# Two scaled scans ahead of a transpose in VectorE's order: a recurrence with matrix state on one core

### Which function is being tuned?

```python
# r, k, v, w, a, b: (4, 8, 768, 40), float32
for t in range(S):
    y[:, :, t] = einsum('bhd,bhde->bhe', rt, state)
    Sa = einsum('bhde,bhe->bhd', state, at)
    state = state * wt[:, :, None, :] - einsum('bhd,bhe->bhde', Sa, bt) \
            + einsum('bhd,bhe->bhde', vt, kt)
x = y as (3072, 320)
x = (1 / (1 + exp(-(x @ w_gate))) * (x @ w_val)) @ w_out
out = max(x @ w1, x @ w2, x @ w3) @ w_out2
```

### What was edited?

It takes ("scan", 1) from behind the low products and puts it directly behind ("scan", 0). VectorE then runs in a turn: plain scans, scaled scans, the transpose of the solve's block (even turns), mask of `gr`, scaling of a, k and b. Before, the scaled scans stood behind the transpose and the mask. The other engines skip the scan entries, so their order stays. LEAD_IN is unchanged.

```diff
     ("vt", 0), ("vt", 1), ("kb", 0),
-    ("t1", 0), ("t1", 1), ("scan", 0), ("labc", 0), ("labc", 1), ("lab", 0),
+    ("t1", 0), ("t1", 1), ("scan", 0), ("scan", 1), ("labc", 0), ("labc", 1), ("lab", 0),
     ("gr", 0),
-    ("low", 0), ("low", 1), ("scan", 1),
+    ("low", 0), ("low", 1),
     ("vt", 2), ("vt", 3),
     ("t2", 0), ("t2", 1), ("scale_a", 0),
```

### What does the profiler show before the change?

The page is one execution under the profiler, slowest core; times in us unless marked ns, Lnnn a source line. Parts: engine busy times, 40 slices in busy tenths (PEclk is TensorE's granted clock), DMA queues, the critical chain, the costliest instruction groups (busy, mean ns, idle before and its releaser), DMA issues. The chain is left out here.

```text
span 1111.9 us, 25069 instructions
## 1 busy us (share of the span) xinstructions
PE 999.0 (90%) x10832; PEld 867.2 (78%) x10832; DVE 490.5 (44%) x652; ACT 347.4 (31%) x636; POOL 239.0 (21%) x375
## 2 busy tenths in 40 slices
PE   3446898989899995999999999999997999999997
PEld 2336787878788895888888888888886888888886
DVE  6664665676664324543333233233225543342432
ACT  1333544534454442332222222222223211111111
POOL 0195959486684600000000000000000000000000
PEclk9565898989999998999999999999998999999999
DMA  5370344544422317520001100000002100000000
GB/s 139 92 201 21 107 122 107 139 126 124 126 78 79 96 47 193 153 65 1 29 1 50 34 1 1 0 0 0 0 0 70 39 24 24 1 24 22 2 24 24
DMA packets 46382, 66.31 MB, mean 60 GB/s; under 512 B 19308, under 2 KB 36204, under 8 KB 45036
## 3 DMA queue, kind: packets, MB, share of 16 engines
q1 hardware_dynamic: 46284, 64.87, 21.2%
HBM read 56.99 MB, written 7.86 MB: 58 GB/s over the span
## 5 line engine op out<-in xcount | busy, mean ns | idle before, releaser
L328 POOL TENSOR_TENSOR inv_step<-inv 128x30 f32<-128x30 f32 (+9 forms) x180 | 115.1, 639 | 129.0 <-DVE inv L593 115.4
L1046 DVE TENSOR_TENSOR hid<-gate,gbank 128x512 f32<-128x512 f32 x72 | 49.5, 688 | 204.1 <-ACT gate L992 204.1
L777 PE MATMUL mbank<-x_hi,w_hi 128*128 128x512 f32 x324 | 127.8, 394 | 6.7 <-DVE w_lo L1231 6.7
L777 PE MATMUL mbank<-x_hi,w_lo 128*128 128x512 f32 x324 | 127.1, 392 | 0.0
L336 POOL TENSOR_TENSOR inv<-inv,inv_step 128x30 f32<-128x30 f32 (+9 forms) x180 | 122.1, 678 | 14.1
L448 PE MATMUL bank<-a_m,lent_w 104*128 104x128 f32 x384 | 67.2, 347 | 60.5 <-issue 38.3
L992 ACT ACTIVATE gate<-gbank 128x512 f32<-128x512 f32 x72 | 43.1, 598 | 226.5 <-PE gbank L777 226.5
L448 PEld LDWEIGHTS bank<-a_m,lent_w 104*128 104x128 f32 x384 | 62.0, 253 | 63.8 <-issue 56.1
L777 PE MATMUL gbank<-x_hi,g_hi 128*128 128x512 f32 x216 | 84.9, 393 | 9.0 <-DVE v_lo L1026 9.0
L1248 DVE TENSOR_TENSOR hid<-hid,mbank 128x512 f32<-128x512 f32 x72 | 49.5, 687 | 97.2 <-PE mbank L777 93.8
L777 PE MATMUL mbank<-x_lo,w_hi 128*128 128x512 f32 x216 | 85.2, 394 | 0.0
(11 more groups left out here) (117 smaller groups left out, 1843.3 us busy)
## 6 DMA issues: line engine op xcount, KB each, us to landing
lent_w<-kb_in SPq DMA_DIRECT2D x12, 832.0 KB
vu_rows<-v_in SPq DMA_DIRECT2D x12, 832.0 KB, 4.7
r_m<-r_in SPq DMA_DIRECT2D x24, 416.0 KB
lent_x<-w_in SPq DMA_DIRECT2D x12, 429.8 KB
a_t<-a_in SPq DMA_DIRECT2D x12, 416.0 KB
x<-y_t SPq DMA_DIRECT2D x96, 40.0 KB
out<-o_sb SPq DMA_DIRECT2D x6, 640.0 KB, 3.2
lent_w<-moe_w SPq DMA_DIRECT2D x18, 128.0 KB, 2.4
```

What stands on the lines that cost most here:

```text
L328: product = nc.gpsimd.tensor_tensor(part, column, row, op=ALU.mult)
L777: last = mm(out, w, x, start=n == 0, stop=n == len(seq) - 1)
L1046: nc.vector.tensor_tensor(hid[:, m % 2, :], gate[:, m % 2, :], p_val[m % 2][:, :], op=ALU.mult).then_inc(hid_done, 1)
```

### How fast was the old version?

| what | before |
|---|---|
| median of three runs | 1121.16 us (1113.32 to 1122.88) |
| the profiled execution: time / span | 1113.64 us / 1111.9 us |
| TensorE matmul busy | 999.0 us (90%) |
| VectorE busy | 490.5 us (44%) |
| ScalarE busy | 347.4 us (31%) |
| GpSimd busy | 239.0 us (21%) |
| mean granted TensorE clock | 0.948 |

### What was predicted before the run?

TensorE was taken as busiest in the eight turns, with VectorE's queue setting its stops before the gram products. Stops 15.4 + clock 6 - solve 3 = 18 us, from 1121 to 1103 us, range 1094 to 1114.

### Did it help?

Faster: a run takes 1.2% less time than it did.

| what | before | with the change |
|---|---|---|
| median of 19 runs each, side by side | 1122.88 us (1113.32 to 1134.68) | 1108.32 us (1101.18 to 1124.92) |
| ratio to before, 95% interval | | 0.9884 [0.9856, 0.9913] |
| profiled execution: time / span | 1113.64 / 1111.9 us | 1103.18 / 1101.4 us |
| TensorE stops put down to L448 and "issue", 90 to 345 us | 17.9 us in 8 | 3.3 us in 5 |
| of these, at the head of a group | 17.9 us in 8 | 1.2 us in 3 |

The ratio is 1.16% or 13.0 us of 1122.88; it compares fast executions alone, as all ratios here do, and so differs from the 14.6 us between the medians. In the two profiles the first matmul of the first layer (L777) starts at 441.25 us before and at 429.87 after, 11.4 us earlier. The spans of these two executions differ by 10.5 us, so the whole gain lies in the recurrence, and the layers behind it took 0.9 us more.

What follows compares the result with a forecast made beforehand.

Steps and rivals of the forecast that it cites:

- 15.4 us of stops: TensorE's stops before the gram products (L448) in eight turns: 17.9 us, less 2.5 kept for what remains in even turns.
- 6 us of clock: Half-speed TensorE work behind the long stops: about half comes back, some 1.5 us in each of four even turns.
- 3 us for the solve: Turns 0 and 1 give back about 3 of their 4 to 6 us gain, against GpSimd's solve.
- The way to slower: The solve's chain, transpose to transpose, sets the pace; moved 3.0 us delay each of four transposes: 1133 us; slower 0.03.

### Why the forecast had the right side and too large a size

The kernel became faster by 1.16% [0.87, 1.44], 13.0 us. Forecast were 18 us (1121 to 1103 us), with 0.78 on faster by over 1%. The side and the mechanism held; whether it is over 1% is likely but not certain, as the interval begins at 0.87. The sum was 15.4 us of stops and 6 us of clock, less 3 us for the solve. Each of its three terms needs a word, since the total came out closer than the terms did.

**The main cause.** In even turns VectorE waited about 4 us for ScalarE's copies before it could transpose the block of the next solve, and behind the transpose stood the scaled scans and the scaling that TensorE's gram products wait for. The change puts the scans, 3.0 us, into the wait. VectorE's wait shrank from 4.07 to 1.14 us in turn 4, the transpose started no later against the copies, and TensorE's stop before the gram products fell from 3.64 to 0.40 us. In the two profiles the four even turns together became 13.2 us shorter and the odd ones 1.4 us longer. With the new order in even turns alone the kernel took 0.9834 [0.9736, 0.9933] of the time before, with it in odd turns alone 0.9982 [0.9947, 1.0018], so the gain is that of the even turns. A lighter solve left the stops of even turns at 3.1 to 3.7 us in the old order, so they weren't GpSimd's doing.

**The stops: sized well, but not kept.** The forecast took 17.9 us of stops before the gram products, kept 2.5 and counted 15.4 us. Of those stops 1.2 us were left, and a wait of 0.6 us for a copy by ScalarE in turn 0, so 16.1 us went. But TensorE's whole idle time in the eight turns fell by only 11.2 us (26.85 to 15.61). Stops inside groups of matmuls, where no semaphore is waited for, rose from 1.7 to 5.7 us (1.72, 1.10, 1.38, 0.92 and 0.61), and other short waits took 0.8 us more. The forecast had no term for them. It also took the stops of odd turns, 3.9 of the 17.9 us, as time gained: they went, but with the new order in odd turns alone no gain was to be seen (0.9982). The stops inside groups are late instructions: each ended 1.25 to 1.57 us behind the landing of a 16,384-byte packet of the instruction queue, here and in seven other kernels. What makes the packets late isn't shown. With the transfers of r and v cut to a small part, the same order had 0.9 us of such stops and ran the eight turns in 220.08 us in place of 229.46; but with all transfers, the new order in even turns alone had 1.4 us of them. The times of whole runs show no saving either: with fewer transfers the ratio was 0.9873 [0.9772, 0.9974].

**The term that failed: the clock, 6 us.** The forecast saw half the clock behind the long stops and gave back 1.5 us in each of four even turns. TensorE's busy time fell by 0.5 us in all (214.39 to 213.85). It did come back in turns 2 and 6 (busy 28.90 to 26.71 and 28.00 to 26.82 us). In turn 0 the clock was low for most of the turn, with a mean of 0.66 before and 0.69 after. Turn 1 lost it anew behind the stop of 1.72 us, the granted clock falling from 1.00 to 0.90 and the busy time rising from 24.83 to 27.57 us; turn 4, with a stop of 1.38 us, kept 0.91. The size was within reach: in the profile of the kernel with the new order in even turns alone, which had no stop in turns 1 and 4, the busy time was 208.33 us, 6.1 less than before. The error was to take a low clock as a price of one wait, when other waits bring it as well.

**The deduction of 3 us for GpSimd: for a reason that didn't hold.** The forecast let the solve end last in turns 0 and 1, which would take about half of the 4 to 6 us that they had to gain. Turn 0 gained 2.84 us, turn 1 lost 3.00, so the two together gained nothing (56.29 us before, 56.45 after). VectorE's wait for the solve in turn 1 did grow from 0.44 to 3.46 us. But TensorE stood nowhere in that turn for what VectorE does behind that wait: its idle time was the stop of 1.72 us, 1.4 us for a copy by ScalarE and 0.3 us for a mask. And with the solve cut from 24.12 to 11.51 us of busy time in turn 1, that turn took 31.32 us as against 30.99. The late block and the slow clock behind it held it. In the two profiles the account is 11.2 us of idle time and 0.5 of clock, 11.8 with the rounding, and nothing for the solve. So the deduction, which wasn't needed, made up for half of the clock term's error of 5.5 us. That far, the closeness of the total is luck.

**The way to slower didn't come.** It needed the moved scans to hold up the transpose of the block for the next solve. VectorE was ready 0.77, 2.18, 1.14 and 1.13 us ahead of ScalarE's copies in the four even turns.

**What stays open.** What makes a block of instructions late, and whether the odd turns are better off with the old order. One profile with it had turns 0 to 7 in 224.58 us, 4.9 less than the full change, since it had no long stop in turns 1 and 4; but that is one execution, and the intervals (0.9834 [0.9736, 0.9933] and 0.9884 [0.9856, 0.9913]) overlap.

### What carries over to other kernels?

Work of an in-order engine that stands behind a wait and doesn't need it belongs in front of it, if it fits into the wait: compare its length (3.0 us) with the idle time ahead (4.07 us), and then ask which engine stood waiting at the end of that queue. When an engine has been given back its stops, count on finding the next limit right below; here TensorE is busy for 26.5 us of a turn of 27.3 at best, and late instructions and the clock behind them left 13.0 us of the 18 that were expected. A gain by the clock is to be counted only where nothing else in the stretch can bring it down again.

### What did the runs show of the hardware?

- TensorE stopped for 0.2 to 2.6 us in the middle of a group of matmuls, without a wait in the code. The stop at the end of turn 1 came behind the same fourth record in five kernels (1.72, 1.62, 0.71, 2.63 and 2.17 us). All 27 such stops ended 1.25 to 1.57 us behind the landing of a 16,384-byte packet of the instruction queue q8, and about 126 matmuls with their weight loads lay between two packets. The Trainium skill's page "Runtime: NRT & Kernel Launch", "Instruction fetch mechanics", has the cost of a block boundary mostly hidden; here it was hidden at most boundaries, and these stops are the exception.
- The granted clock of TensorE fell to 0.55 over the 3.35 us behind the stop of 1.72 us, and to 0.63 over the 3.02 us behind that of 1.38 us (236.98 to 240.00 us). It can fall later: with the new order in odd turns alone it was 0.92 for the 2.04 us behind a stop of 1.62 us and 0.55 in the next 3.41 us, and with fewer transfers 1.00 for 1.89 us behind a stop of 0.71 us and then 0.52 for 3.55 us. Behind stops of 1.10 and 0.92 us it stayed full. So the length of one stop doesn't decide it.
- GpSimd's smallest multiplication took 0.25 us in the kernel before (at 106.88 us) and 3.35 us at 106.96 us with the change, where VectorE's three scaling instructions, with two operands in SBUF, ran beside it from 106.70 to 110.20 us. The Trainium skill's page "SBUF — State Buffer", section "Who interferes with whom", calls the port pair that the two engines share an exclusive lock, and has a VectorE instruction with two inputs in SBUF contend with a GpSimd instruction that reads SBUF. This row fits, as it ends 0.11 us behind the last of the three, though it spans all of them, and spans on GpSimd are rough. The slowing goes both ways. Beside the solve's large steps (128x234 and up) the two scaled scans of turn 1 took 1.45 and 1.64 us before; in the old order with a short solve (128x20 and less beside them) they took 1.26 and 1.23 us, and these small steps took 1.07 us and more, where one of 128x24 just ahead took 0.23 us.

```profile
106.96 3.35 POOL L328 TENSOR_TENSOR inv_step<-inv 128x30 f32<-128x30 f32 x1 [9.93 <-DVE inv L593]
```
